# Output matmuls of a linear-attention stage with values and state stationary, in four column tiles of 32

**Trace summary.** How to read it: one execution, slowest core, us unless ns; L and a number is a source line. 1 busy time by engine, 2 the same in 40 slices (tenths; PEclk the granted TensorE clock), 3 DMA queues, 4 the chain that set the end, 5 groups by cost and what they waited for, 6 DMA issues and landing times.

```text
span 1133.3 us, 20248 instructions
## 1 busy us (share of the span) xinstructions
PE 1030.3 (91%) x6215; PEld 965.4 (85%) x6216; DVE 581.8 (51%) x993; ACT 557.1 (49%) x1029; POOL 351.5 (31%) x342
## 2 busy tenths in 40 slices
PE   0489999999988999999999999995499999999996
PEld 0268888898987999999999999995479999999995
DVE  4578869986755554455554555554522222222221
ACT  5647657664436666666566666653022222222221
POOL 0124224342401546353443526260012222222211
PEclk9859979999968999999999999997599999999999
DMA  9225543532503766555463747473777767772110
GB/s 180 42 43 100 92 85 55 94 58 50 161 29 123 245 210 216 173 182 199 155 227 129 257 137 249 139 243 120 232 245 253 250 208 243 255 249 74 36 35 2
DMA packets 209973, 172.10 MB, mean 152 GB/s; under 512 B 152583, under 2 KB 157762, under 8 KB 209536
## 3 DMA queue, kind: packets, MB, share of 16 engines
q1 hardware_dynamic: 202832, 160.01, 48.8%
q0 software_dynamic: 3968, 10.82, 3.0%
q10 hardware_dynamic: 3120, 0.59, 0.4%
HBM read 111.58 MB, written 61.18 MB: 152 GB/s over the span
## 4 chain that ended last, share of the span: by engine, by line
PE 82%; DVE 7%; DMA 4%; issue 3%; ACT 3%; DVEq 0%; ACTq 0%; POOL 0%; POOLq 0%
PE bank L1551 18%; PE bank L1562 18%; PE bank L1689 12%; PE bank L1659 11%; PE bank L1503 3%; DMA wexp<-expert_parts 3%; PE bank L1506 3%; PE bank L1490 3%; PE bank L1667 2%; PE bank L1463 2%; PE bank L1480 1%; PE bank L1581 1%; PE bank L1470 1%; PE bank L1447 1%; PE bank L1448 1%
## 5 line engine op out<-in xcount | busy, mean ns | idle before, releaser
L1373 DVE SCALAR_TENSOR_TENSOR rr<-bank,rr 128x384 f32<-128x384 f32 x128 | 71.3, 557 | 141.8 <-ACT rr L898 141.6
L1551 PE MATMUL bank<-x_hi,win_lo 128*128 (+1 forms) x384 | 134.6, 350 | 2.8 <-DVE range L1359 2.8
L642 POOL CAST ew_hi<-ew_raw 128x512 fp32r<-128x512 f32 x96 | 63.4, 660 | 236.8 <-DMA ew_raw<-in_moe_w 236.7
L644 POOL TENSOR_TENSOR ew_lo<-ew_raw,ew_hi 128x512 fp32r<-128x512 f32 x96 | 130.3, 1357 | 15.0 <-issue 7.1
L1562 PE MATMUL bank<-wout_hi,g_lo 128*128 128x384 f32 x384 | 129.2, 337 | 2.0 <-DVE g_lo L1378 2.0
L1551 PE MATMUL bank<-x_hi,win_hi 128*128 (+1 forms) x384 | 130.8, 341 | 0.0
L1551 PE MATMUL bank<-x_lo,win_hi 128*128 (+1 forms) x384 | 130.6, 340 | 0.0
L1562 PE MATMUL bank<-wout_hi,g_hi 128*128 128x384 f32 x384 | 129.0, 336 | 0.0
L1562 PE MATMUL bank<-wout_lo,g_hi 128*128 128x384 f32 x384 | 128.7, 335 | 0.0
L1689 PE MATMUL bank<-wexp,hT_hi 128*128 x496 | 127.1, 338 | 0.0
L963 ACT CAST hT_hi<-bank 128x512 fp32r<-128x512 f32 x62 | 33.3, 590 | 185.2 <-PE bank L1667 185.2
(11 more groups left out here) (196 smaller groups left out, 2256.0 us busy)
## 6 DMA issues: line engine op xcount, KB each, us to landing
wexp<-expert_parts SPq DMA_DIRECT2D x96, 512.0 KB, 4.7
ew_raw<-in_moe_w SPq DMA_DIRECT2D x96, 256.0 KB, 3.0
expert_parts<-ew_hi SPq DMA_DIRECT2D x96, 256.0 KB, 2.0
expert_parts<-ew_lo SPq DMA_DIRECT2D x96, 256.0 KB, 2.4
ar<-in_a_re SPq DMA_DIRECT2D x24, 192.0 KB, 4.5
qs<-in_q SPq DMA_DIRECT2D x24, 192.0 KB, 2.9
ks<-in_k SPq DMA_DIRECT2D x24, 192.0 KB, 3.7
vs<-in_v SPq DMA_DIRECT2D x24, 192.0 KB, 2.7
```

Source lines behind the costliest of these rows:

```text
L642: nc.gpsimd.tensor_copy(ew_hi[:, i % PB, :], ew_raw[:, i % PB, :]).then_inc(piece_hi, 1)
L644: nc.gpsimd.tensor_tensor(ew_lo[:, i % PB, :], ew_raw[:, i % PB, :], ew_hi.bitcast(F32)[:, i % PB, :], ALU.subtract).then_inc(piece_split, 1)
L1373: nc.vector.scalar_tensor_tensor(out=r, in0=bank[f % HB][:, 0:GT], scalar=TURN, in1=r, op0=ALU.mult, op1=ALU.mult).then_inc(g_full, 1)
L1551: last = mm(bank[f % HB][:, 0:GT], w[:, kk, f * P:(f + 1) * P], x[:, bass.ds(g * G, G), kk, :], start=(m == 0), stop=(m == len(parts) - 1))
```

**Starting point.**

| | before |
|---|---|
| time, median of 3 runs | 1136.02 us (1120.31 to 1140.7) |
| the profiled execution: its time, its span | 1135.06 us, 1133.3 us |
| PE (TensorE matmul) busy, share of the span | 1030.3 us, 91% |
| PEld (weight loads) busy | 965.4 us, 85% |
| DVE (VectorE) busy | 581.8 us, 51% |
| ACT (ScalarE) busy | 557.1 us, 49% |
| POOL (GpSimd) busy | 351.5 us, 31% |
| PE's share of the chain that ended last | 82% |
| output matmuls on that chain | L1503 3%, L1506 3% |

**Task.**

```python
for t in range(S):
    ar, ai = a_re_n[:, :, t, :, None], a_im_n[:, :, t, :, None]
    new_re = ar * S_re - ai * S_im
    new_im = ar * S_im + ai * S_re
    kv = np.einsum('bhd,bhe->bhde', k[:, :, t], v[:, :, t])
    S_re, S_im = new_re + kv, new_im
    y[:, :, t] = np.einsum('bhd,bhde->bhe', q[:, :, t], S_re)
# next layer
x = y.transpose(0, 2, 1, 3).reshape(B * S, H * D)   # 3072 x 384
h = x @ w_in
g = h * np.cos(h)
x2 = g @ w_out
# then the expert layer on x2
```

**Change tried.**

`output` now has the values and the state as the stationary operand and the masked scores and the turned q as the moving one, so that its sums come out as features x steps, directly in the layout that the next layer wants. The 384 features do not fall on heads of 48 at the borders of 128, so the stationary operand is cut into pieces of 32 columns, each in one of four column tiles of the array, and the values and the state are laid out with 64 columns for each head, of which the last 16 are zeros. A piece that spans two heads takes two matmuls. The order goes round the four column tiles. The result goes to banks 6 and 7 in turn; `y_row`, its copy and `turn_rows` go, and `high_x` and `low_x` read the new banks.

```diff
-    vs = place("vs", [P, RING, M])
+    WIDE = 64
+    vs = place("vs", [P, RING, H, WIDE])
-    y_row = place("y_row", [P, M])
-    state = place("state", [2 * D, 3, H, D])
+    state = place("state", [2 * D, 3, H, WIDE])
...
+    QUARTER = 32
+    def quarter_turns():
+        turns = [[None] * 4 for _ in range(8)]
+        for quarter in range(4):
+            at_turn = 0
+            for kk in range(KC):
+                pair, third = divmod(4 * kk + quarter, 3)
+                parts = (((2 * pair, 0),), ((2 * pair, QUARTER), (2 * pair + 1, D)), ((2 * pair + 1, 80),))[third]
+                steps = [(h, 2 * pair * WIDE + col, of_state) for of_state in (False, True) for h, col in parts]
+                for m, (h, col, of_state) in enumerate(steps):
+                    closes = (m == len(parts) - 1, m == len(steps) - 1)
+                    turns[at_turn][quarter] = (kk, h, col, m == 0, closes, of_state)
+                    at_turn += 1
+        return turns
+    quarters = quarter_turns()
...
+        nc.gpsimd.memset(vs[:, :, :, D:WIDE], 0.0).then_inc(pads, 1)
+        nc.gpsimd.memset(state[:, :, :, D:WIDE], 0.0).then_inc(pads, 1)
...
-        def copy_y(n):
+        def high_x(n):
             act.wait_ge(y_done, n + 1)
-            wait(act, x_ps, n)
-            nc.scalar.copy(y_row[:, :], bank[6][:, 0:M]).then_inc(y_copied, 1)
-
-        def high_x(n):
-            act.wait_ge(x_ps, n + 1)
-            nc.scalar.copy(x_hi[:, n, :, :].rearrange("p k t -> p (k t)"), bank[7][:, 0:M]).then_inc(x_hi_done, 1)
+            nc.scalar.copy(x_hi[:, n, :, :].rearrange("p k t -> p (k t)"), bank[6 + n % 2][:, 0:M]).then_inc(x_hi_done, 1)
...
         def step(n):
             j, at_tile = divmod(n, G)
-            if n >= 2:
-                high_x(n - 2)
...
             if n > 0:
-                copy_y(n - 1)
+                high_x(n - 1)
...
         def output(n):
...
-            wait(pe, y_copied, n)
+            wait(pe, x_copied, n - 1)
             if c > 0:
                 pe.wait_ge(state_ready, outers_to(n))
-            for h in range(H):
-                last = mm(bank[6][:, h * D:(h + 1) * D], aT[:, h, :], vs[:, n % RING, h * D:(h + 1) * D],
-                          start=True, stop=(c == 0))
-                if c > 0:
-                    last = mm(bank[6][:, h * D:(h + 1) * D], qT[:, n % 2, h, :], state[:, n % 3, h, :],
-                              start=False, stop=True)
+            values = vs[:, n % RING, :, :].rearrange("p h w -> p (h w)")
+            states = state[:, n % 3, :, :].rearrange("p h w -> p (h w)")
+            for turn in quarters:
+                for quarter, (kk, h, col, opens, closes, of_state) in enumerate(turn):
+                    if of_state and c == 0:
+                        continue
+                    dst = bank[6 + n % 2][quarter * QUARTER:(quarter + 1) * QUARTER, kk * P:(kk + 1) * P]
+                    weights, moving = (states, qT[:, n % 2, h, :]) if of_state else (values, aT[:, h, :])
+                    last = mm(dst, weights[:, col:col + QUARTER], moving, start=opens,
+                              stop=closes[c > 0], tile_position=(0, quarter * QUARTER))
             last.then_inc(y_done, 1)
-
-        def turn_rows(n):
-            pe.wait_ge(y_copied, n + 1)
-            wait(pe, x_copied, n)
-            for kk in range(KC):
-                last = nc.tensor.transpose(bank[7][:, kk * P:(kk + 1) * P], y_row[:, kk * P:(kk + 1) * P],
-                                           ident[:, :])
-            last.then_inc(x_ps, 1)
```

More of the change, by code:

```diff
@@ L250, in build @@
     consts_v = sem("consts_v")
+    pads = sem("pads")
     a_in = [sem("a_in0"), sem("a_in1")]
@@ L301, in build @@
     y_done = sem("y_done")
-    y_copied = sem("y_copied")
-    x_ps = sem("x_ps")
     x_copied = sem("x_copied")
@@ L453, in load_v @@
             wait(sp, u_done, outers_to(n - RING + 1))
-            sp.dma_start(shape3(vs[:, n % RING, :]), rows_of(v, n)).then_inc(v_in[n % RING], 16)
+            sp.dma_start(vs[:, n % RING, :, 0:D], rows_of(v, n)).then_inc(v_in[n % RING], 16)
         def store_row(n):
@@ L863, in _ @@
         act.wait_ge(q_ready, NT)
-        high_x(NT - 2)
         high_wout(0)
-        copy_y(NT - 1)
         high_x(NT - 1)
@@ L1177, in low_x @@
             dve.wait_ge(x_hi_done, n + 1)
-            nc.vector.tensor_tensor(x_lo[:, n, :, :].rearrange("p k t -> p (k t)"), bank[7][:, 0:M],
+            nc.vector.tensor_tensor(x_lo[:, n, :, :].rearrange("p k t -> p (k t)"), bank[6 + n % 2][:, 0:M],
                                     x_hi.bitcast(F32)[:, n, :, :].rearrange("p k t -> p (k t)"),
@@ L1197, in next_state @@
             if c > 0:
-                nc.vector.tensor_tensor(stmp[:, :, :], u, state[:, n % 3, :, :], ALU.add).then_inc(schain, 1)
+                nc.vector.tensor_tensor(stmp[:, :, :], u, state[:, n % 3, :, 0:D], ALU.add).then_inc(schain, 1)
                 dve.wait_ge(schain, b * (C - 2) + c)
                 u = stmp[:, :, :]
-            nc.vector.tensor_tensor(state[:, (n + 1) % 3, :, :], u,
+            nc.vector.tensor_tensor(state[:, (n + 1) % 3, :, 0:D], u,
                                     gdec[:, n, :, None].to_broadcast([2 * D, H, D]),
@@ L1438, in _ @@
         pe.wait_ge(consts_v, 1)
+        pe.wait_ge(pads, 2)
         def phase(n, dst):
@@ L1481, in outer @@
                           kf[:, n % 2, h, :, :].rearrange("p s d -> p (s d)"),
-                          vs[:, n % RING, h * D:(h + 1) * D], start=True, stop=True)
+                          vs[:, n % RING, h, 0:D], start=True, stop=True)
             last.then_inc(u_done, 1)
@@ L1536, in _ @@
             score(n, 1)
-            if n > 0:
-                turn_rows(n - 1)
             if n + 2 < NT:
@@ L1541, in _ @@
         output(NT - 1)
-        turn_rows(NT - 1)
         def into(n, g, f):
```

**Forecast.** The prediction took TensorE to bound the kernel where the change acts: 7 us off the tiles with two column tiles abreast, plus the copy and turn leaving the end, about 8 us less, gave 1128 us, range 1100 to 1205 us.

**Effect.** Change in run time: -3.0%.

With the change the kernel takes 1096.84 us (median of 4 runs, 1096.51 to 1097.18), against 1135.53 us before: a ratio of 0.970, 95% interval 0.961 to 0.980, or 38.7 us less. The runs before spread over 20 us, those after over less than 1 us; the experiments show what goes with that spread.

A forecast was written before the change was run, and what follows sets the result against it.

The forecast's parts named there:

- TensorE sets the pace where the change acts: Attention, 100 to 300 us: TensorE busy 95 to 96%, VectorE 82% and 78%, so TensorE's added or removed work sets the time.
- The width of the stationary operand sets the price of an output matmul before: Old output matmuls: halves cost 0.111 us with 48 moving columns, outer products' 0.083 us with 96 stationary; streamed columns don't count.
- A half that streams 128 columns takes 0.112 us: New output matmuls: price of each of 64 halves a row tile, taken as 1.79/16 us.
- Two column tiles abreast, 3.6 us a tile: New output: only neighbouring quarters' halves overlap, so 32 x 0.112 = 3.6 us, 0.3 us less in each of 24 tiles, 7 us.
- No overlap of the column tiles in float32, 1208 us: New output's strongest slower case: each tile takes 3.3 us more (1.5 without state), 72 us; slower by over 2%: chance 0.33.
- Four abreast would give 1105 us, as VectorE lets 1.2 of 2.1 us a tile pass: New output, faster case: four column tiles overlap, 2.1 us off a tile, of which VectorE passes perhaps 1.2 us.
- The copy and the turn, left out, bring a small gain: Attention: each tile's 0.33 us turn goes; at the very end a 0.5 us copy and 0.9 us turn leave the chain.
- 1128 us: Whole kernel: the forecast time, about 8 us less than before, with two column tiles abreast.
- faster by over 2%: Whole kernel: outcome class given chance 0.22, against 0.45 for within 2% and 0.33 for slower by over 2%.

**Why the time was not the one predicted.**

The time fell from 1135.5 to 1096.8 us by two causes of about the same size. The step of the prediction that failed is the overlap of the column tiles, taken as two abreast where four run abreast; the clock was missing from its sum.

The first cause is the four column tiles side by side. They cut the output of a row tile from 3.9 us, the turn included, to 1.94 us. A kernel without column tiles, which streams the same operands past 48 stationary columns one matmul after the other and has no turn either, took 1119.7 us: the streams side by side brought 22.9 us, at a granted clock of the attention of 0.94 there and 0.93 after the change.

The second is TensorE's clock. Streaming 128 instead of 48 columns in the kernel before, with nothing else changed and each matmul still 0.22 us, brought 1135.7 us down to 1112.4 us, as the granted clock of the attention rose from 0.88 to 0.97. From there the whole change, the copy and the turn included, brought only another 15.5 us. The parts do not simply add: after the change the clock of that stage is 0.93 and not 0.97, and what the column tiles would bring at the clock of before was not measured.

Point by point:

- *TensorE sets the pace where the change acts.* Right in the main for the kernel before: with 128 columns streamed and nothing taken out, 53 us less at the lower level of the clock made the attention 23 us shorter, where TensorE's pace alone would give 27 us. After the change it held less: between 100 and 200 us VectorE was busy 90.5% and TensorE 85%, and with 1.34 us reductions cut from VectorE the kernel took 1085.8 us instead of 1096.8 us.
- *The width of the stationary operand sets the price of an output matmul before.* The traces agree: 0.111 us a half with 128 columns loaded and 0.083 us with 96, both with 48 streamed; and streaming 128 past the same operand left it at 0.11 us. The Trainium skill, page "TensorE: Matmul & The Clock Gate", section "LDWEIGHTS (loading the stationary operand)", says that a load costs by its columns and not by its rows, about the column count over 1.2 in ns, an estimate of 107 and 80 ns here, and this trace agrees. The recorded loads agree in their steps: 192, 166, 122 and 109 ns with 128, 96, 48 and 32 columns, 0.8 to 0.9 ns for each column more. But "not what streams past" was true of the matmul's time only, not of the clock.
- *A half that streams 128 columns takes 0.112 us.* Right, but the row behind it, the scores, loads 128 columns too and could not tell which of the two it paid for. With 48 columns loaded and 128 streamed a half took 0.11 us as well.
- *Two column tiles abreast, 3.6 us a tile.* This is the step that failed. It rested on the thought that the two halves of one float32 matmul stand next to each other and block the queue. The trace shows the first halves of four matmuls starting within 0.02 us and their second halves 0.11 us later, and the output takes 1.94 us. With the order changed to two tiles in turn the output took 3.23 us and the kernel 1109.9 us, with one tile after another 5.91 us and 1160.7 us. The Trainium skill, page "TensorEngine Tiling (Array Packing)", section "Key Properties", says that different tiles can execute weight loads and matmuls in parallel; this case's trace agrees, in float32, by 1.94 against 5.91 us.
- *No overlap of the column tiles in float32, 1208 us,* was the strongest way to the slower side. It did not happen: the tiles do overlap. Even with one tile after another the kernel took 1160.7 us, as TensorE reached ahead across the borders between tiles (5.91 us and not 7.2) and the clock stood at 0.96 instead of 0.88.
- *Four abreast would give 1105 us, as VectorE lets 1.2 of 2.1 us a tile pass.* The direction was right: VectorE did keep some back, its waits in 200 us of the stage growing from 7.9 to 26.0 us. The time came out 8 us lower than this case, whose sum had no term for the clock; how much VectorE let pass of each tile's 2 us was not measured.
- *The copy and the turn, left out, bring a small gain,* some 9 us (24 turns of 0.33 us, and 1.4 us at the end of the stage). Small it was: with these alone left out the kernel took 1125.5 us against 1133.9 us, and the ratio of 0.996, 0.993 to 1.000, leaves 0 to 8 us.
- *1128 us.* This was 31 us too high; the time lies 3 us below the range of 1100 to 1205 us, and "faster by over 2%", which came true, had a chance of 0.22. The kernel with two tiles in turn splits the miss. It is the case that the prediction reckoned with, and it took 1109.9 us: 13 us of the miss are the tiles that ran four abreast, and 18 us would have been there with two. Of these 18, the output of 3.23 instead of 3.6 us can explain some 8 (0.37 us in 20 tiles, less in 4). The rest is most likely the clock, which stood at 0.97 in that kernel's attention where the sum had left it at 0.88.

That the clock mattered could have been seen ahead, though not which way it would go. In the profile before, the last 24 us of the attention stood at 0.50, with output matmuls of 0.43 us on the chain, and the time of before spread from 1120 to 1141 us. The prediction took its prices from rows at the upper level and priced the whole stage by them.

**What to carry to other kernels.**

Small matmuls that can be cut into pieces of 32 stationary columns should take turns between the four column tiles, one matmul each; the order alone was worth 64 us here, 1160.7 against 1096.8 us. Where a matmul waits for its weight load anyway, see whether more columns can stream in that time: it costs nothing on the chain, and the granted clock of the stretch may rise. Before a cut in one engine's work is priced, sum the granted clock over the stage and look at how near the next engine stands; both changed the worth of 43 us of removed work.

**What the runs showed of the hardware that was not expected.**

- In float32 the two halves of a matmul do not start one behind the other when neighbours use other column tiles: four first halves start within 0.02 us, then, 0.11 us later, four second halves.
- With eight matmuls of one column tile in a row, TensorE began the next tile's matmuls beside the last of this one: 5.91 us for 64 halves, where 7.2 us would be one stream after another.
- Two kernels with the same number of matmuls of the same duration, differing in streamed columns (48 or 128), were granted 0.88 and 0.97 of the clock in one stage, a difference of 2.1% in the whole time. The kernels that stream 128 columns in the output stood at 0.93 to 0.97, the two that stream 48 at 0.85 and 0.88. Why 0.93 in some and 0.97 in others was not settled. Streamed columns are not all of it: the kernel with whole heads, which streams 128 columns at 0.22 us a matmul and has one turn less in each tile, took 1119.7 us at 0.94, and the old form with 128 streamed 1112.4 us at 0.97. In the kernel after the change TensorE waits longer for VectorE, 26.0 us against 8.2 us between 100 and 300 us, but with whole heads it does not (10.2 us).
